# Routing each block of tokens as it comes, four expert tiles beside the last routing, and forget factors fetched by DMA

## The chip, the cores and the metric

The program runs on one core of one Trainium2 chip. The time is the device time of one execution in microseconds (us), the median of several runs. The engines are TensorE (PE in the profile), VectorE (DVE), ScalarE (ACT), GpSimd (POOL) and the queue of SyncE (SP), which here only issues DMAs. They run side by side and wait for each other on semaphores.

## What is computed

An mLSTM-like recurrence over 768 steps for 4 x 8 heads of width 40, a dense feed-forward of 3072 tokens (320 to 2048 and back, squared ReLU), and a top-1 mixture of 8 experts (320 to 1024 and back), all in float32:

```python
m_new = np.maximum(f_gate[:, :, t] + m, i_gate[:, :, t])
f_stab = np.exp(f_gate[:, :, t] + m - m_new)      # the forget factor of step t
...
x = attn_out.transpose(0, 2, 1, 3).reshape(3072, 320)
h = np.maximum(x @ w_in, 0.0); x = (h * h) @ w_out
logits = x @ w_gate
expert_idx = np.argmax(logits, axis=1)
gate_w = softmax(logits)[np.arange(N), expert_idx]
for e in range(8):
    xe = x[expert_idx == e]
    out[expert_idx == e] = gate_w * (np.maximum(xe @ w1[e], 0.0) @ w2[e])
```

With the inputs of seed 0 the experts 0 to 7 get 132, 536, 327, 98, 1008, 708, 95 and 168 tokens, which makes 28 tiles of at most 128 tokens (2, 5, 3, 1, 8, 6, 1, 2). Experts 4 and 5 have 737 and 462 tokens already after six of the eight blocks.

## The kernel before

Float32 products are made of float32r parts: every operand is split into a high part (a cast on ACT) and a low part (a subtraction), and three products are summed. The 3072 tokens are 24 tiles of 128, and three tiles make a block; there are 8 blocks. All five engines run the same nest of loops (`run_blocks`, `half`): three tiles alone, then block 0 beside the tiles of block 1, then a loop of three turns with two blocks each, then block 7 with no tile beside it. A block has 16 steps. In step f, PE does `first_product` (x by `w_in`, 128 columns of the hidden layer, eight matmuls), a part of `mix` of one tile (the recurrence, in six parts d = 0 to 5), and `second_product` of step f - 2. The order on each engine is the order of the code; nothing is reordered.

Names that the prediction uses:

- `forget8`, `forget`, `row_of`: for each tile POOL writes a 64 x 1024 operand (`forget8`), and PE multiplies it by ones (two matmuls of 512 columns in `mix`, d = 1) so that the forget factors stand in all 128 partitions of two PSUM banks; DVE scans them into `decay`. The score matmuls (d = 2) write one of these banks, so they wait for `decays`.
- `square` (DVE), `ghi` (ACT), `glo` (POOL): the hidden layer's square and its two parts, one each per step, in a ring of two.
- `copy_x2`, `x2`, `x2_rows`: ACT copies a finished block (three banks `bank_o`) to SBUF at step 2 of the next block. PE turns it (`turn_x2`), makes the logits in steps 12 to 14, DVE chooses (`top_of`, `choose`) and writes the gate weight (`gate`) at step 15, and SP stores the block to DRAM. There is one `x2` buffer, so the next copy waits for that store.
- After the last block: DVE turns all 3072 one-hot rows into positions and tables (`rank`, `slot_hot`, `place`, some 45 instructions), PE multiplies `place` by `slot_tok` to find which token stands in which row of which tile, and POOL gathers the 31 possible tiles (28 in use) of rows into `slot_rows` by 31 indirect DMAs.
- Expert phase, one tile ("slot") after the other, `slot(s)`: PE turns the rows of slot s + 1 (`ex_transpose_x`), does `ex_second(s - 1)`, turns the hidden layer (`ex_transpose_h(s)`), does `ex_first(s + 1)`. DVE copies rows from `slot_rows` into `ex_x` (`take_rows`), splits, and scales (`scale_y`). Experts go in the order 0 to 7. Weights of expert e + 2 replace those of e: SP loads into `raw`, ACT casts (`split_hi`), POOL subtracts (`split_lo`), six pieces each. After that POOL stores the finished slots of expert e in a burst of indirect DMAs (`store_slots`).

Of the kernel before, what the change touches and what calls it, by code (L numbers as in the profile page):

```python
# [37 lines left out]
def build(nc, q, k, v, i_gate, f_gate, o_gate, w_in, w_out, w_gate, w1, w2, out):  # L38
# [17 lines left out]
    SLOTS = TILES + E - 1  # L56
    FULL = TILES
    SW = SLOTS + SLOTS % 2
# [6 lines left out]
    GROUPS = [1, 1, 2, 3] + [4] * 6  # L65
    assert sum(GROUPS) == SLOTS
    PART = TILES // 4
# [3 lines left out]
    x2_rows = nc.dram_tensor("x2_rows", (T, DM + 1), F32, kind="Internal").ap()  # L71
# [15 lines left out]
    def region(*tensors):  # L87
# [6 lines left out]
    (slot_rows,), tables_at = at(slots_at, ("slot_rows", (P, SLOTS, DM + 1), F32))  # L94
# [27 lines left out]
    (forget8, forget, row_of), end = at(  # L122
        raw_at, ("forget8", (P, H, P), F32R), ("forget", (2 * B * H, S), F32R), ("row_of", (2 * B * H, NC, B * H), F32))
# [22 lines left out]

    keep, thresh, col_id = region(
        ("keep", (P, E, TILES), F32), ("thresh", (P, E, TILES), F32), ("col_id", (P, P), F32))

    (slot_id, tok_id, one_e, rank, begins, begin, cnt, upto, base, ntile, send, sbegin, past), end = at(  # L150
# [13 lines left out]
        ("ex_x", (P, 3 * P), F32))  # L164
    assert end <= x2_end
    (hT_hi, hT_lo), end = at(acts_at, ("hT_hi", (P, NF2, P), F32R), ("hT_lo", (P, NF2, P), F32R))
    assert end <= acts_at + 4 * (4 * BT * 2 + 2 * BT + 4 * BT + 2 * RING * BT)

    with ExitStack() as ctx:
        def bank(name):  # L170
# [57 lines left out]
        def nth(b, c):  # L228
            return b * NC + c
# [1128 lines left out]
```

## Time and profile before

| | us |
|---|---|
| median of 3 runs | 940.13 (938.29 to 941.99) |
| the profiled execution's own time | 942.17 |
| its span, first to last instruction | 940.4 |
| PE busy | 828.1 (88%) |
| DVE busy | 598.1 (64%) |
| POOL busy | 419.1 (45%) |
| ACT busy | 243.7 (26%) |
| mean granted TensorE clock | 0.928 |

The three parts of the span are: tiles alone to 60 us, the eight blocks to 592.5 us, routing and experts from there to the end. In the last part the busy shares are lower than in the middle one. A busy share of PE is an average over parts with different limits, so each part is read by itself.

### The profile page before, as it was taken

Reading aid. Unit: us, or ns where it says so; the run is one execution under the profiler, and the core shown is the slowest. Engines: PE = TensorE matmul, PEld = TensorE weight load, DVE = VectorE, ACT = ScalarE, POOL = GpSimd, SP = SyncE. Lnnn points to the kernel's source line nnn. Section 1 sums busy time; section 2 is a strip of 40 time slices with the busy share of each in tenths; the row PEclk is TensorE's granted clock in tenths of the full one; section 3 lists DMA queues with packets and bytes.
Section 4 is the critical chain, followed back from the end, with each engine's and each line's share of the span. In section 5 each row is a group of like instructions: output and inputs, shape, how many; then the busy total and the mean of one; then the engine's idle time right before and its main releaser. Section 6 shows DMA issues by size and latency. Waiting matters only on the chain.

```text
span 940.4 us, 17294 instructions
## 1 busy us (share of the span) xinstructions
PE 828.1 (88%) x5373; PEld 777.0 (83%) x5374; DVE 598.1 (64%) x1072; ACT 243.7 (26%) x564; POOL 419.1 (45%) x369
## 2 busy tenths in 40 slices
PE   7779999999989999989999999456589879987984
PEld 6678899999989999989999999344488769977974
DVE  6858866676656677666677532652477677684763
ACT  3233333333233333333233354301102130020110
POOL 4347644344333444234344276557614672053161
PEclk9869999999989999989999999658699999997998
DMA  9444232222222222222220422245422442032000
GB/s 177 84 83 90 30 47 39 29 51 29 29 52 29 29 51 29 30 51 29 29 50 1 124 72 74 68 112 162 109 63 67 139 133 84 0 92 86 0 35 19
DMA packets 121691, 58.87 MB, mean 63 GB/s; under 512 B 102575, under 2 KB 115887, under 8 KB 121616
## 3 DMA queue, kind: packets, MB, share of 16 engines
q1 hardware_dynamic: 118784, 48.92, 24.7%
q0 software_dynamic: 2832, 9.03, 3.2%
q8 instruction: 37, 0.61, 0.3%
q14 instruction: 38, 0.31, 0.1%
HBM read 50.06 MB, written 8.53 MB: 62 GB/s over the span
## 4 chain that ended last, share of the span: by engine, by line
PE 64%; DVE 17%; issue 8%; another core or an unknown queue 5%; DMA 2%; ACT 1%; DVEq 1%; POOL 1%; SPq 0%; ACTq 0%; POOLq 0%
PE bank_h L1066 15%; PE bank_o L1202 14%; PE bank_o L1308 10%; PE bank_b L1136 4%; PE bank_h L1283 4%; DVE state L870 2%; PE bank_c L1128 2%; DVE hT_hi L1021 2%; PE bank_h L1287 2%; PE bank_c L1141 2%; DMA x_rows<-x 2%; DVE ex_x L997 1%; PE bank_a L1147 1%; PE bank_h L1184 1%
## 5 line engine op out<-in xcount | busy, mean ns | idle before, releaser
L517 POOL TENSOR_TENSOR g_lo<-g,g_hi 128x384 fp32r<-128x384 f32 x128 | 130.7, 1023 | 254.1 <-ACT g_hi L603 254.0
L471 POOL TENSOR_TENSOR expert_w<-raw,expert_w 128x1024 fp32r<-128x1024 f32 (+2 forms) x48 | 105.0, 2211 | 152.3 <-ACT expert_w L571 150.3
L603 ACT CAST g_hi<-g 128x384 fp32r<-128x384 f32 x128 | 65.9, 515 | 283.7 <-DVE g L754 275.6
L1202 PE MATMUL bank_o<-wout_hi,g_hi 128*128 128x320 f32 x384 | 129.2, 337 | 2.5 <-ACT x L610 1.6
L1202 PE MATMUL bank_o<-wout_hi,g_lo 128*128 128x320 f32 x384 | 120.4, 314 | 0.0
L1202 PE MATMUL bank_o<-wout_lo,g_hi 128*128 128x320 f32 x384 | 120.4, 314 | 0.0
L1308 PE MATMUL bank_o<-expert_w,hT_hi 128*128 x448 | 111.1, 337 | 4.1 <-DVE hT_lo L1023 3.6
L571 ACT CAST expert_w<-raw 128x1024 fp32r<-128x1024 f32 (+2 forms) x48 | 44.0, 975 | 268.6 <-PE bank_h L1287 149.7
L754 DVE TENSOR_TENSOR g<-relu 128x384 f32<-128x384 f32 x128 | 79.8, 623 | 46.1 <-ACT relu L651 39.1
L1308 PEld LDWEIGHTS bank_o<-expert_w,hT_hi 128*128 128x128 f32 x448 | 82.4, 208 | 6.2 <-issue 5.6
L1202 PEld LDWEIGHTS bank_o<-wout_hi,g_hi 128*128 128x128 f32 x384 | 73.7, 192 | 7.3 <-issue 2.8
L1029 DVE TENSOR_SCALAR slot_rows<-bank_o,slot_rows 128x320 f32 x28 | 15.4, 551 | 94.1 <-PE bank_o L1308 52.1
L1202 PEld LDWEIGHTS bank_o<-wout_lo,g_hi 128*128 128x128 f32 x384 | 74.0, 193 | 0.9
L1202 PEld LDWEIGHTS bank_o<-wout_hi,g_lo 128*128 128x128 f32 x384 | 73.8, 192 | 0.0
L1308 PE MATMUL bank_o<-expert_w,hT_lo 128*128 x224 | 73.8, 329 | 0.0
L1066 PE MATMUL bank_h<-xT_hi,win_hi 128*128 128x384 f32 x256 | 68.2, 348 | 3.9 <-ACT relu L651 2.4
L1066 PE MATMUL bank_h<-xT_hi,win_lo 128*128 128x384 f32 x256 | 67.3, 344 | 0.0
L1066 PE MATMUL bank_h<-xT_lo,win_hi 128*128 128x384 f32 x256 | 66.3, 340 | 0.0
L651 ACT ACTIVATE relu<-bank_h 128x384 f32<-128x384 f32 x128 | 63.3, 495 | 7.7 <-PE bank_h L1066 7.5
L484 POOL TENSOR_TENSOR forget<-forget,row_of 64x1024 fp32r<-64x1024 f32 x24 | 49.6, 2066 | 9.1 <-DVE forget L746 9.1
L809 DVE RECIPROCAL osig<-osig 128x320 f32<-128x320 f32 x24 | 51.7, 2153 | 0.8
L1066 PEld LDWEIGHTS bank_h<-xT_hi,win_hi 128*128 128x128 f32 x256 | 43.8, 193 | 6.2 <-ACT relu L651 4.0
(246 smaller groups left out, 1830.1 us busy)
## 6 DMA issues: line engine op xcount, KB each, us to landing
raw<-in_moe_w_dram SPq DMA_DIRECT2D x16, 512.0 KB, 3.5
raw<-in_moe_w_dram SPq DMA_DIRECT2D x16, 480.0 KB, 3.7
raw<-in_moe_w_dram SPq DMA_DIRECT2D x16, 256.0 KB, 3.9
x_rows<-x SPq DMA_DIRECT2D x8, 481.5 KB, 3.4
q_in<-in_q_dram SPq DMA_DIRECT2D x24, 160.0 KB, 3.2
k_in<-in_k_dram SPq DMA_DIRECT2D x24, 160.0 KB, 3.9
v_in<-in_v_dram SPq DMA_DIRECT2D x24, 160.0 KB, 4.3
o_in<-in_o_gate_dram SPq DMA_DIRECT2D x24, 160.0 KB, 4.0
```

What stands on the lines that cost most here:

```text
L471: pool.tensor_tensor(lo, raw[0:rows, slot, 0:cols], hi[0:rows].bitcast(F32), ALU.subtract).then_inc(lo_split, 1)
L484: pool.tensor_tensor(forget8[0:2 * B * H, :, :], forget[:, c * P:(c + 1) * P].bitcast(F32).unsqueeze(1).to_broadcast([2 * B * H, H, P]), r ...
L517: pool.tensor_tensor(g_lo[:, r, :], g[:, s, :], g_hi[:, r, :].bitcast(F32), ALU.subtract).then_inc(glo_ready, 1)
L571: act.copy(hi, raw[:, slot, 0:cols]).then_inc(hi_split, 1)
L603: act.copy(g_hi[:, r, :], g[:, s, :]).then_inc(ghi_ready, 1)
L651: act.activation(relu[:, step % 2, :], bank_h[step % 2][:, 0:BT], ACT.Relu).then_inc(relu_ready, 1)
L754: dve.tensor_tensor(g[:, s, :], relu[:, s, :], relu[:, s, :], ALU.mult).then_inc(g_ready, 1)
L809: dve.reciprocal(osig[:, :, :], osig[:, :, :]).then_inc(osig_steps, 1)
L1066: ins = pe.matmul(dst, a, z, start=(n == 0), stop=(n == len(pairs) - 1))
L1136: ins = pe.matmul(bank_b[:, h * DV:(h + 1) * DV], probs[:, h % 2, h // 2 * P:(h // 2 + 1) * P], vw[:, par, h, :], start=True, stop=True)
L1202: ins = pe.matmul(bank_o[j][:, 0:DM], part[:, r, t], w[:, f, :], start=(f == 0 and n == 0), stop=(f == NF - 1 and n == 2))
L1308: ins = pe.matmul(bank_o[0][:, 0:DM], part[:, c, :], weights(e, col, DM), start=(c == 0 and n == 0), stop=(c == NF2 - 1 and n == 2))
```

## The change

- **Forget factors.** `f_row` is stored once to DRAM (`forget_rows`); SP then loads for each tile 2 x 4 heads x 128 values into all 128 partitions (two DMAs of 256 KB). POOL's `forget8`, PE's two matmuls and their banks are gone, and the score matmuls no longer wait for `decays`. At the start SP waits for `f_row` before it issues the loads of the feed-forward weights.
- **Ranks per block.** `x2` has two buffers, and its rows hold the 320 values, the last 64 again, the gate weight and the token's number (386 words). At step 1 of each block PE ranks the block before the last among the tokens of its expert (`rank`, four matmuls with 80 columns in all), ACT copies the ranks, DVE makes row numbers (`destine`, five instructions at step 2), and at step 4 POOL scatters the three tiles of that block by three indirect DMAs into `regions`, one region of DRAM for each expert. SP's store of each block is gone.
- **Last block.** DVE sorts the experts by their tokens up to then (`order_experts`, eleven instructions at step 1). Block 6 is turned, chosen, ranked and scattered within block 7.
- **Four early slots.** Two tiles of each of the two largest experts are done from blocks 0 to 6 while block 7 is turned, chosen, ranked, counted (`count_last`, some 27 instructions) and scattered.
- **Plain loads.** SP loads each slot's rows from its region by two plain DMAs (128 x 1536 bytes and 128 x 8 bytes), with two buffers `ex_x`. The 31 gathers and DVE's `take_rows` are gone. Rows behind a region's last token are filled from a table (`pad`): four stores before the early slots, eight (one for each expert, each with a register load ahead of it) after `count_last` began.
- **Experts** go in the order of their size at that time: 4, 5, 1, 2, 7, 0, 6, 3, with 6, 4, 5, 3, 2, 2, 1, 1 slots left after the early ones. From the third on, ACT issues the weight loads, between its casts.

PE in block 0, `mix` d = 1 of a tile, before (L1066 is `first_product`, L1118 the broadcast of the forget factors, L1128 the scores):

```order
L1066 MATMUL bank_h<-xT_rest,win_hi 128x384
L1066 MATMUL bank_h<-xT_rest,win_lo 128x384
L1118 MATMUL bank_a<-forget_72,ones 128x512
L1118 MATMUL bank_b<-forget_72,ones 128x512
L1066 MATMUL bank_h<-xT_hi,win_hi 128x384 x2
```

In the changed kernel the two rows of L1118 are gone and nothing stands in their place; the same rows are missing for each of the 24 tiles.

PE after the last `second_product` (L1202), before: L1232 turns block 7, L1238 makes its logits, L1244 to L1251 route all tokens, L1264 turns the first slot's rows, L1283 begins `ex_first(0)`:

```order
L1202 MATMUL bank_o<-wout_hi,g_lo 128x320
L1232 MATMUL bank_a<-ident,x_91 128x128 x3
L1232 MATMUL bank_b<-ident,x_91 128x128 x3
L1232 MATMUL bank_c<-ident,x_91 128x128 x3
L1238 MATMUL bank_h<-wg,x2T 128x8 x9
L1244 MATMUL bank_b<-hot,ones 128x192
L1246 MATMUL bank_a<-hot,after 128x192
L1251 MATMUL bank_c<-slot_tok,place 128x32 x24
L1258 TENSOR_LOAD more_i
L1258 ISA x2
L1264 MATMUL bank_c<-ident,ex_x 128x128 x3
```

And now, from the last `second_product` (L1377) on: L1432 and L1436 are `ex_first`, L1330 turns block 7, L1413 a slot's rows, L1446 the hidden layer:

```order
L1377 MATMUL bank_o<-wout_hi,g_lo 128x320
L1432 MATMUL bank_h<-expert_w,ex_part_88 128x512 x2
L1432 MATMUL bank_h<-expert_w,ex_part_90 128x512 x2
L1432 MATMUL bank_h<-expert_w,ex_rest 128x512
L1432 MATMUL bank_h<-expert_w,ex_part_88 128x512 x2
L1432 MATMUL bank_h<-expert_w,ex_part_90 128x512 x2
L1432 MATMUL bank_h<-expert_w,ex_rest 128x512
L1436 MATMUL bank_h<-expert_w,ex_part_88 128x512 x4
L1436 MATMUL bank_h<-expert_w,ex_rest 128x512 x2
L1330 MATMUL bank_o<-ident,x_98 128x128 x9
L1413 MATMUL bank_c<-ident,ex_x_89 128x128 x3
L1446 MATMUL bank_a<-ident,ex_h 128x128 x4
```

Expert work stands where the engine had only routing work, and the 24 matmuls of L1251 are gone.

DVE in the loop over slots, before (L997 is `take_rows`, L1014 the ReLU, L1003 to L1007 the split):

```order
L997 ISA
L997 TENSOR_SCALAR ex_x<-slot_rows 128x320
L997 ISA
L997 TENSOR_SCALAR ex_x<-slot_rows 128x64
L1012 ISA
L1014 TENSOR_SCALAR ex_h<-bank_h 128x512
L1012 REGISTER_ALU
L1014 TENSOR_SCALAR ex_h<-bank_h 128x512
L1003 CAST ex_hi<-bank_c 128x256
```

And now (L1147 the ReLU, L1136 the split):

```order
L1195 ISA
L1147 TENSOR_SCALAR ex_h<-bank_h 128x512
L1145 REGISTER_ALU
L1147 TENSOR_SCALAR ex_h<-bank_h 128x512
L1134 REGISTER_ALU
L1136 CAST ex_part_88<-bank_c 128x256
```

The copy ahead of the ReLU is gone; every instruction that is left in the loop reads PSUM.

The diff, cut to its core:

```diff
@@ SP
+            def load_forget(b, c):
+                n = nth(b, c)
+                need(sp, decays, (n - 1) * 2)
+                rows = forget_rows.rearrange("(b a s) (c t) -> s c b a t", a=HB, s=2, t=P)
+                for s in range(2):
+                    piece = rows[s, c, b] if static(b) else ...
+                    sp.dma_start(forget_bc[c % 2][:, s, :].rearrange("p (a t) -> p a t", t=P),
+                                 piece.partition_broadcast(P)).then_inc(forget_in[c % 2], 16)
...
             load_tile(0, 0)
             load_tile(0, 1)
+            sp.wait_ge(gate_dve, 7)
+            sp.dma_start(forget_rows, f_row[:, :]).then_inc(forget_stored, 16)
+            sp.wait_ge(forget_stored, 16)
+            load_forget(0, 0)
+            load_forget(0, 1)
             for n in range(FIRST_PIECES):
                 load_ffn(n)
...
-            for n, size in enumerate(GROUPS):
-                sp.wait_ge(gathered[n], 16 * size)
-                sp.sem_inc(rows_ready, size)
...
+            sp.wait_ge(early_padded, 64)
+            sp.wait_ge(x2_stored, STORED * BLOCKS)
+            for s in range(EARLY):
+                row = sp.value_load(early_at_i[0:1, s // 2:s // 2 + 1], ...)
+                need(sp, ex_xT, s - 1)
+                load_slot(s, s % 2, row + s % 2 * P)
...
+            sp.wait_ge(last_counted, 1)
+            for e in range(E):
+                pad_rows(last_rows_i, e, 1, last_padded)
+            sp.wait_ge(routed, 1)
+            last_slot = sp.value_load(more_i[0:1, 0:1], ...) + (FULL - 1)
+            sp.wait_ge(last_padded, 16 * E)
+            sp.wait_ge(x2_stored, STORED * (BLOCKS + 1))
@@ POOL
+            def scatter(par):
+                for j in range(TB):
+                    pool.indirect_dma_start(out=regions, out_offset=bass.IndirectOffsetOnAxis(ap=dest_i[:, j:j + 1], axis=0),
+                                            in_=x2[:, par, j, :], in_offset=None, ...).then_inc(x2_stored, 16)
...
-                            pool.tensor_tensor(forget8[0:2 * B * H, :, :], forget[:, c * P:(c + 1) * P]..., row_of[...]...,
-                                               ALU.mult).then_inc(forget8_ready, 1)
...
                         glo(m, step - 1)
+                        if step == SCATTER_AT and later:
+                            scatter(1 - block_par(tiles))
+                        if tiles is None and step == 12:
+                            pool.wait_ge(dest_ready, BLOCKS)
+                            scatter(0)
...
-            for group, size in enumerate(GROUPS):
-                for _ in range(size):
-                    pool.indirect_dma_start(out=slot_rows[:, s, :], out_offset=None, in_=x2_rows, ...)
@@ ACT
+                act.copy(x2[:, par, j, DM:GATE], bank_o[j][:, 2 * P:DM])
+                act.copy(x2[:, par, j, 0:DM], bank_o[j][:, 0:DM]).then_inc(x2_copied, 1)
@@ DVE
             relu_h(2)
+            take_ranks(2, bank_o[2])
+            destine(BLOCKS + 1)
+            split_x(3)
+            scale_y(1)
+            count_last()
+            split_h(2)
+            dve.wait_ge(routed, 1)
@@ PE
-                        pe.matmul(dst[:, :], ones[:, :], forget8[:, s::2, :], start=True, stop=True).then_inc(forget_bc, 1)
...
+            ex_first(0, 0)
+            turn_block(2, last, 1, bank_o)
+            ex_transpose_x(1, 1, 0)
+            ex_transpose_h(0)
+            ex_first(1, 0)
+            block_logits(2, bank_o[1])
+            slot(1, 1, 0, 0, 1)
+            block_ranks(last, bank_o[2])
+            slot(2, 0, 1, 0, 1)
+            ex_second(2, 1)
+            pe.wait_ge(routed, 1)
```

## Rows read from the trace of the kernel before

**Rows 1.** Busy time by windows: length, then PE, PEld, DVE, ACT, POOL, clock, DMA.

```profile
455.00:530.00 75.00, 74.02 (x544) 71.58 (x543) 53.36 (x93) 24.55 (x68) 30.44 (x32) 1.00 0.25 55
```

**Rows 2.** Timeline of PE in one block: start, length, instruction.

```profile
187.92 0.73 PE L1184 MATMUL bank_h<-wg,x2T 128*128 128x8 f32 x6
188.51 1.10 PE L1147 MATMUL bank_a<-vw,kw 128*128 128x82 f32 x8
...
199.25 0.39 PE L1118 MATMUL bank_a<-forget,ones 128*128 128x512 f32 x1
...
199.71 0.31 PE L1202 MATMUL bank_o<-wout_hi,g_hi 128*128 128x320 f32 x1
```

**Rows 3.** Timeline where the loop turns back; in brackets idle time and releaser.

```profile
269.24 0.56 DVE L754 TENSOR_TENSOR g<-relu 128x384 f32<-128x384 f32 x1 [3.25 <-issue]
...
270.99 1.07 ACT L610 COPY x<-bank_o 128x320 f32<-128x320 f32 x3
...
272.78 0.58 PE L1128 MATMUL bank_c<-qT,kT 40*128 40x128 f32 x1 [2.64 <-DVE decay L797]
```

**Rows 4.** Timeline of DVE at the start.

```profile
10.33 0.06 DVE L730 MEMSET f_row<- 64x6 f32 x1
...
16.62 1.22 DVE L797 TENSOR_TENSOR_SCAN decay<-bank_a,ident 128x512 f32<-128x512 f32 x1 [2.61 <-PE bank_a L1118]
```

**Rows 5.** Timeline of block 7, POOL and PE.

```profile
583.80 1.00 POOL L517 TENSOR_TENSOR g_lo<-g,g_hi 128x384 fp32r<-128x384 f32 x1 [2.37 <-ACT g_hi L603]
...
587.71 0.31 PE L1202 MATMUL bank_o<-wout_hi,g_hi 128*128 128x320 f32 x1
```

**Rows 6.** Timeline of PE from the last block to the first expert matmul.

```profile
592.21 0.31 PE L1202 MATMUL bank_o<-wout_hi,g_lo 128*128 128x320 f32 x1
...
626.78 1.22 PE L1283 MATMUL bank_h<-expert_w,ex_hi 128*128 x2 [1.75 <-DVE ex_rest L1007]
```

**Rows 7.** Timeline of all engines in the second slot.

```profile
649.50 0.39 PE L1283 MATMUL bank_h<-expert_w,ex_hi 128*128 x1 [1.49 <-issue]
...
663.22 1.00 POOL L535 DMA_INDIRECT slot_rows<-x_rows,from_i  x1 [0.30 <-issue]
...
665.69 0.58 PE L1287 MATMUL bank_h<-expert_w,ex_rest 128*128 x1 [1.50 <-issue]
667.47 0.55 DVE L1029 TENSOR_SCALAR slot_rows<-bank_o,slot_rows 128x320 f32 x1 [22.93 <-remote]
```

**Rows 8.** Timeline of PE in the third slot, four eighths of `ex_second`.

```profile
675.31 0.46 PE L1308 MATMUL bank_o<-expert_w,hT_hi 128*128 x2
...
677.07 0.60 PE L1297 MATMUL bank_a<-ident,ex_h 128*128 128x128 f32 x4
```

**Rows 9.** Timeline of PE, `ex_transpose_x` of slots 5, 6 and 27 (23 such rows).

```profile
694.56 0.49 PE L1264 MATMUL bank_c<-ident,ex_x 128*128 128x128 f32 x3
702.92 0.49 PE L1264 MATMUL bank_c<-ident,ex_x 128*128 128x128 f32 x3
...
908.95 0.55 PE L1264 MATMUL bank_c<-ident,ex_x 128*128 128x128 f32 x3 [2.71 <-DVE ex_x L997]
```

**Rows 10.** Timeline without PE around slots 20 and 21.

```profile
842.03 3.81 POOL L471 TENSOR_TENSOR expert_w<-raw,expert_w 128x960 fp32r<-128x960 f32 x2
842.10 3.80 DVE L997 TENSOR_SCALAR ex_x<-slot_rows 128x320 f32 x2
...
855.06 0.99 POOL L551 DMA_INDIRECT out_dram<-slot_rows,to_i  x1 [0.30 <-issue]
857.61 0.55 DVE L1029 TENSOR_SCALAR slot_rows<-bank_o,slot_rows 128x320 f32 x1 [9.22 <-remote]
```

**Rows 11.** One line's instructions: engine's queue, operation, ns min/median/max.

```profile
L1258 PEldq TENSOR_LOAD <-more_i x1: 497/497/497, 619.6 to 619.6; - x1
```

**Rows 12.** DMA issues: out<-in, queue, count, KB each, median us to landing.

```profile
x_rows<-x SPq DMA_DIRECT2D x8, 481.5 KB, 3.4
```

**Rows 13.** Timeline of DVE in the routing, one of its small instructions.

```profile
610.26 0.18 DVE L947 TENSOR_SCALAR low_i<-pos_i 128x24 int32<-128x24 int32 x1
```

More of the change, by code:

```diff
@@ new lines, in _, with pad_rows @@
+            sp.wait_ge(ordered, 1)
+            expert = expert_labelled(sp, 0)
+            for n in range(NEP):
+                load_expert_piece(sp, 0, n, expert)
+            expert = expert_labelled(sp, 1)
+            for n in range(2):
+                load_expert_piece(sp, 1, n, expert)
+            def pad_rows(rows_i, e, times, done):
+                row = sp.value_load(rows_i[0:1, e:e + 1], min_val=0, max_val=E * REGION - 2 * P)
+                for n in range(times):
+                    sp.dma_start(regions[bass.ds(row + n * P, P), :], pad[:, :]).then_inc(done, 16)
@@ L696, in _ @@
[L696 to L707 removed]
+            expert = expert_labelled(act, 2)
@@ L879, in half @@
                         mix(tiles[0], tiles[1] + j, d)
-                    if prev and step == CHOOSE_AT:
+                    if tiles is None and step == 1:
+                        order_experts()
+                    if prev and step == RANKS_AT + 1:
+                        destine(m)
+                    if prev and tiles is not None and step == CHOOSE_AT:
                         dve.wait_ge(logits_copied, (m - 1) * TB + TB)
+                        top_of(m - 1)
+                    if tiles is None and step == 6:
+                        take_logits(1, bank_a)
                         top_of(m - 1)
@@ L1310, in ex_second @@
                 ins.then_inc(slot_done, 1)
-            ex_transpose_x(0)
-            def slot(s, first=False, last=False):
-                e_before = None if first else expert_of(s - 1)
-                e_next = None if last else expert_of(s + 1)
-                if not last:
-                    ex_transpose_x(s + 1)
-                if not first:
-                    ex_second(s - 1, e_before)
-                ex_transpose_h(s)
-                if not last:
-                    ex_first(s + 1, e_next)
@@ L1326, in _, with slot @@
-            ex_first(0, expert_of(0))
-            slot(0, first=True)
-            with pe.Fori(1, FULL - 1) as s:
-                slot(s)
-            with pe.Fori(FULL - 1, SLOTS - 1) as s:
-                with pe.If(s < last_slot):
-                    slot(s)
-            slot(last_slot, last=True)
+            def slot(s, par, turn, e_before, e_next):
+                ex_transpose_x(s + 1, 1 - par, turn + par)
+                ex_second(s - 1, e_before)
+                ex_transpose_h(s)
+                ex_first(s + 1, e_next)
@@ new lines, in next_slot @@
+            def next_slot(turn, par):
+                s = turn * 2 + par
+                slot(s, par, turn, expert_of(s - 1), expert_of(s + 1))
+            last = BLOCKS - 1
+            second_product(last, NF - 2)
+            ex_transpose_x(0, 0, 0)
+            second_product(last, NF - 1, True)
+            pe.wait_ge(relu_ready, BLOCKS * NF)
+            ex_first(0, 0)
[3 more added lines that the diff above has]
+            ex_first(1, 0)
```

734 lines of the change are left out of this document (411 added, 323 removed).

## The prediction

> **What bounds the kernel now.** I read the page's busy shares first, then windows of 75 us, then the timeline of each place where PE's share falls. The kernel has three parts. In the blocks PE is the bound: 74.0 of 75 us busy at full clock [rows 1]. What is taken from PE there is gained one for one, what is taken from others is not, except where the loop turns back: DVE stands 3.25 us in "issue" and PE then waits 2.64 us for `decay` [rows 3]. From the last FFN matmul, 592.5 us, to the first expert matmul, 626.8 us, PE has only routing work, and the chain runs on DVE's small instructions, the permutation matmuls and a gather [rows 6]. In the expert part a slot takes 8.36 us when nothing is late (702.92 - 694.56), but slots 5 to 27 take (908.95 - 694.56) / 22 = 9.74 us [rows 9], and slot 1 is far worse: PE gets out one matmul in 1.4 to 2.1 us from 649.5 to 665.7 and DVE stands still for 22.93 us, while POOL issues its gathers back to back; both run again 1 to 4 us after the last gather, issued at 663.22 [rows 7].
>
> **The change part by part.** The sum is made against the profiled execution's own time, 942.2 us, which is 2.0 above the median of the three runs; I take the same difference off the median, 940.1.
>
> *Forget factors, in the blocks.* The two matmuls of L1118 take 0.46 us of PE (199.25 to 199.71, the next matmul) [rows 2]. 21 of the 24 tiles lie beside blocks where PE is the bound: -9.7 us. The three first tiles wait for DVE, so nothing there. POOL's freed time is not on the path. The DMAs that come instead: tile n's loads go out when `kw` of tile n - 2 is ready, at step 2 of that tile, eight steps before tile n begins, and a step takes (592.5 - 60) / 128 = 4.2 us (eight blocks of 16 steps between the times given with the profile): 33 us ahead. Two of 256 KB against a 481 KB DMA that lands in 3.4 us [rows 12] are hidden by some 30 us of cover. If that cover were gone they would cost about 4 us a tile.
>
> *Forget factors, at the start.* `f_row` is final at 10.39 us and the first scan began at 16.62 [rows 4]. Now: a store of 96 KB, then two loads of 256 KB, each about 3.4 us to landing by [rows 12], plus a microsecond for issues: 18 us, so the scan is 1.5 us late; but the score matmuls no longer stand between scan and product, which gives about as much back. I take 0; bounds -1.5 and +4 (the loads queue behind those of the second tile). The Trainium skill, DMA: Bandwidth & Descriptors, section Anatomy of one DMA, gives about 2.0 us plus bytes over 436 GB/s; by that the two loads land 0.8 us sooner and the term would be -1. The weights of the feed-forward, which SP now issues after that, are wanted only when the tiles alone are well under way, 60 us long in all; nothing for them.
>
> *Ranks per block.* Four small matmuls; six of 8 columns advance PE by 0.59 us (187.92 to 188.51) [rows 2], so 0.4 us in each of seven blocks: +2.8. DVE's `destine` (five instructions of 0.18 us and their semaphores, 1.3 us) stands ahead of `square(2)`, the three scatters (1.0 us each with 0.3 between, as the gathers [rows 7]) ahead of `glo(4)`. In block 7, where steps are shortest, `glo` of step 13 is done at 584.8 and read at 587.71 [rows 5]: 2.9 us of cover, against which the scatter, 3.9 us, comes after a `glo` already done. In the others a step is longer and so is the cover. What is late next after that would be `second_product`. I take 0 for blocks 1 to 6, and +1.5 for block 7, where `order_experts` (eleven small instructions, 2.5 us) stands ahead of `square(1)`; bounds 0 and +10 together.
>
> *x2's second buffer and the scores' wait.* The wait of `copy_x2` for the store reaches PE only with tenths. At the two turns of the loop the scores lose their 2.64 us wait [rows 3], but right behind them `second_product(0)` waits for `copy_x2`, which ended at 272.06 and gets three short copies more. That leaves about 1 us a turn: -2; bounds 0 and -10 (also the slow clock behind the wait).
>
> *From the last FFN matmul to slot 5.* Before: 592.5 to 694.56 [rows 6, 9], 102 us. Now PE does in this stretch five `ex_first`, three `ex_second` and the transposes: five slots' work less two `ex_second` of 3.5 us (677.07 - 675.31 is half of one) [rows 8]: 5 x 8.36 - 7.0 = 34.8. With block 7's transposes, logits and ranks, some 31 small passes of 0.1 us or a little more [rows 2], 3.5: 38.3. Waits: DVE's ReLU, `take_turned` and split stand between `ex_first(0)` and `ex_first(1)`, nine instructions; I take 3.5, between 2 and 6; `count_last`, some 27 instructions of 0.18 us with 0.03 between [rows 13], a few longer, 6 us, of which PE's own work covers 1.5: 4.5, since `split_h(2)` is queued behind it and `ex_second(2)` waits for that. Then slot 4's rows: eight pads, each with a register load of 0.50 us [rows 11] and about as much again for its checks and the DMA's issue, 9 to 10 us, start when `count_last` starts; then `routed`, two more register loads, 3.4 us to landing [rows 12]. That ends about 5.5 us after PE could go on. All in all 38.3 + 13.5 = 52 us: -50. This holds only if the 20 us of [rows 7] go with the 31 gathers; bounds -62 and -25.
>
> *Slots 5 to 27.* 214.4 us now, 22 x 8.36 = 184 without waits: 30 us are lost [rows 9]. Where: at each change of expert `take_rows`, which reads and writes SBUF, takes 3.80 us beside POOL's split of 3.81 us, and ends with it, and PE waits; and once DVE stood 9.22 us behind a burst of eight stores [rows 10]. `take_rows` is gone. The bursts of stores are not (6, 4, 5, 3, 2, 2, 1, 1), so I keep 7 of the 30: -23; bounds -30 and -10. Weights: with one-slot experts 26 and 27 last, POOL needs some 12 us for an expert's six pieces (two in 3.81 [rows 10]) and two slots' time, 16.7 us, lie between a buffer's release and its use, as before with experts 6 and 7: 0. ACT now issues the loads only after its last cast of the expert before; at the two-slot experts that leaves some 3 us of cover.
>
> *Sum:* -9.7 + 0 + 2.8 + 1.5 - 2 - 50 - 23 = -80.4; 942.2 - 80.4 = 861.8, and for the median 859.7. I predict **860**.
>
> **The rivals.**
>
> *The stall of slot 1 stays.* It fell on the first pass through the slot loop, code that PE and DVE had not run yet. For it: the rows say "issue" and a 3 us stall also stands where the long loop turns [rows 3]. Against: DVE's second stall, 9.22 us, came in a loop long in use and also ended with a burst of POOL's DMAs [rows 10]. If it stays, about 22 us come back: 882. The Trainium skill, Runtime: NRT & Kernel Launch, section Instruction fetch mechanics, says that a taken branch outside the window at hand forces a fetch; the changed tail has more loops and branches, so by that rule this rival gains.
>
> *All waits go.* `count_last` and the pads are covered, the bursts of six cost nothing, the turns of the loop lose wait and slow clock: 10 + 7 + 8 less: 835.
>
> *Weights become the bound.* If ACT's loads and POOL's splits and stores queue up, each of the last four experts waits up to 4 us: 876.
>
> *Slower.* The broadcast loads read the same 2 KB of DRAM 128 times. If one tile's pair took more than the 30 us of cover plus 80 / 21 = 3.8 us, each tile would stall PE and all would be given back; at 40 us a pair it would be 21 x 6 more than that: about 986, slower. The rows have nothing of this kind; a plain 481 KB DMA takes 3.4 us [rows 12], a tenth.
>
> **How the numbers follow.** Forecast 0.60, stall stays 0.13, all waits go 0.14, weights 0.08, slower 0.04, no change 0.01 (gains and new waits cancel by chance). The first's own range is 846 to 874. For 8 in 10 I take 838 to 884: it leaves out half of "all waits go", the slower cases and a little of the first's flanks. Within 0.5%, 935.4 to 944.8, is what a measurement cannot tell from no change. Faster 0.95, same 0.01, slower 0.04.
>
> **What would show it.** In the blocks, windows of 75 us with PE at 74, and each block with three tiles shorter by 1.4 - 0.4 = 1.0 us; no wait of DVE's scan on `forget_bc`. Right behind block 7 a stretch with expert matmuls and PE over 70% busy, a wait of `ex_second(2)` on DVE of 3 to 6 us and one for slot 4's rows of about 5. Slot distances of 8.4 us also where experts change. Wrong would be: single matmuls at 1.4 us distance marked "issue" in the tail; PE waiting for `expert_w` of POOL; a gap in front of `decay` in each tile; scatters that delay `g_lo`.

## The result and the profile after

| | us |
|---|---|
| changed kernel, median of 4 runs | 847.12 (843.38 to 850.04) |
| kernel before, 4 runs | 939.21 (935.12 to 941.99) |
| ratio | 0.902, 95% interval 0.8963 to 0.9078 |
| profiled execution after: own time, span | 849.91, 848.0 |
| its mean granted TensorE clock | 0.960 (before 0.928) |

The change is faster by 92 us; 80 were forecast. The two profiled executions differ by 940.4 - 848.0 = 92.4 us of span, and that is laid out here by stages. A stage runs from one matmul's start to another's: the first `xT_hi,win_hi` matmul of block 0 and of block 7, the end of the last FFN matmul, the `ex_transpose_x` of the slots 5 and 27. A second profile of the changed kernel (experiment 9) has 60.9, 460.9, 57.0, 51.3, 187.7 and 31.3 us. The start, which no experiment alters, varies most: 57.4 to 62.2 us over all runs.

| stage | before | after | difference | forecast |
|---|---|---|---|---|
| start and tiles alone | 60.0 | 59.7 | -0.2 | 0 |
| blocks 0 to 6 | 481.2 | 461.2 | -20.1 | -9.7 + 2.4 - 2 = -9.3 |
| block 7 | 51.3 | 57.2 | +5.9 | +0.4 + 1.5 = +1.9 |
| to slot 5 | 102.0 | 50.9 | -51.1 | -50 |
| slots 5 to 27 | 214.4 | 187.6 | -26.7 | -23 |
| from there to the end | 31.4 | 31.4 | 0 | 0 |

Busy time by windows (length, PE, PEld, DVE, ACT, POOL, clock, DMA) of the changed kernel: one stretch of blocks, as in [rows 1], one behind a turn of the loop, and the tail.

```profile
455.00:530.00 75.00, 74.54 (x535) 72.53 (x535) 53.90 (x119) 29.32 (x85) 30.37 (x32) 1.00 0.12 26
...
399.00:404.00 5.00, 5.00 (x41) 4.60 (x40) 4.80 (x6) 2.23 (x9) 2.67 (x4) 1.00 0.15 27
...
568.00:572.00 4.00, 3.85 (x15) 3.85 (x16) 3.46 (x1) 0.30 (x1) 3.24 (x3) 0.57 0.24 63
...
612.00:616.00 4.00, 4.00 (x19) 4.00 (x19) 2.19 (x4) 0.00 (x0) 0.00 (x0) 0.60 0.56 192
616.00:621.40 5.40, 1.05 (x7) 0.79 (x5) 0.00 (x0) 0.00 (x0) 0.00 (x0) 0.82 0.25 76
621.40:626.40 5.00, 4.92 (x17) 4.05 (x18) 3.87 (x9) 0.00 (x0) 0.98 (x1) 0.50 0.35 79
...
720.00:780.00 60.00, 60.00 (x361) 54.34 (x360) 40.59 (x79) 10.06 (x12) 30.71 (x20) 1.00 0.48 141
```

PE is 74.5 of 75 us busy in the blocks and 60 of 60 in the slots. What is left stands mainly in three places: the start, block 7 and the handover to slot 4.

**The turn of the loop.** The same place as [rows 3], one turn later, in the changed kernel's timeline:

```profile
397.08 0.56 DVE L838 TENSOR_TENSOR g<-relu 128x384 f32<-128x384 f32 x1 [3.00 <-issue]
397.55 3.11 DVE L967 TENSOR_TENSOR_SCAN decay<-forget_bc,ident 128x512 f32<-128x512 f32 x2
...
399.84 0.49 ACT L690 COPY x<-bank_o 128x320 f32<-128x320 f32 x1
...
400.08 0.37 PE L1267 MATMUL bank_c<-qT,kT 40*128 40x128 f32 x1
...
401.17 0.42 PE L1377 MATMUL bank_o<-wout_hi,g_hi 128*128 128x320 f32 x1
```

DVE still stands 3.00 us in "issue", but PE no longer waits behind it, neither for `decay` nor for the copies of x2, which end at 400.3, and its clock stays at 1.00 (the window 399 to 404). Before, PE ran there at the lower level after its wait; this is the kernel before, same columns:

```profile
269.00:274.00 5.00, 2.36 (x17) 2.04 (x17) 3.06 (x4) 2.23 (x6) 1.08 (x2) 0.83 0.01 4
274.00:279.00 5.00, 5.00 (x23) 4.78 (x22) 4.31 (x6) 0.90 (x2) 1.99 (x3) 0.50 0.51 80
```

The first four steps of the block behind a turn took 21.1 and 21.4 us; now 15.5 each, as in block 1, which has no turn ahead of it (15.5 in both kernels).

DVE also comes to the turn earlier. One of its instructions ahead of it, in the kernel before beside POOL's product for the forget factors, and in the changed kernel (other line numbers):

```profile
261.46 2.31 POOL L484 TENSOR_TENSOR forget<-forget,row_of 64x1024 fp32r<-64x1024 f32 x1
261.93 1.87 DVE L768 TENSOR_TENSOR logit_sums<-logit_sums,top_logit 128x24 f32<-128x24 f32 x1
```

```profile
261.56 0.71 DVE L852 TENSOR_TENSOR logit_sums<-logit_sums,top_logit 128x24 f32<-128x24 f32 x1
```

DVE's gap at the turn began 4.3 us after the start of the block before, 2.7 and 2.4 us after it now.

**Block 7.** POOL's scatters and `g_lo`, then PE and DVE behind them:

```profile
563.51 0.99 POOL L540 DMA_INDIRECT regions<-x,dest_i  x1 [0.16 <-issue]
...
566.09 0.98 POOL L540 DMA_INDIRECT regions<-x,dest_i  x1 [0.30 <-issue]
567.08 1.01 POOL L598 TENSOR_TENSOR g_lo<-g,g_hi 128x384 fp32r<-128x384 f32 x1
...
568.15 0.44 PE L1377 MATMUL bank_o<-wout_hi,g_hi 128*128 128x320 f32 x1 [1.77 <-POOL g_lo L598]
...
568.20 3.46 DVE L838 TENSOR_TENSOR g<-relu 128x384 f32<-128x384 f32 x1 [4.10 <-POOL g_lo L598]
```

Three scatters stand ahead of `g_lo`, PE waits 1.77 us for it and then runs at a mean clock of 0.57 (568 to 572). This is what the prediction named as a sign that it was wrong.

**From the last FFN matmul to slot 5.** PE's waits between 575 and 630 us, grouped (total, times, longest), then `ex_transpose_x` of the slots 5, 6 and 27, which answer to [rows 9]:

```profile
PE bank_c L1413 <- DMA meta<-regions: 4.4, 1, 4.4
PE bank_o L1457 <- DVE hT_lo L1156: 2.9, 1, 2.9
PE bank_h L1432 <- DVE ex_rest L1140: 1.6, 1, 1.6
```

```profile
628.96 0.49 PE L1413 MATMUL bank_c<-ident,ex_x 128*128 128x128 f32 x3
637.40 0.49 PE L1413 MATMUL bank_c<-ident,ex_x 128*128 128x128 f32 x3
...
816.61 0.49 PE L1413 MATMUL bank_c<-ident,ex_x 128*128 128x128 f32 x3
```

These are the three waits of the forecast: for slot 4's rows 4.4 (5.5 said), for DVE's split behind `count_last` 2.9 (4.5), between the first two slots 1.6 (3.5). Slot distances are 8.4 to 8.7 us but for one of 10.1, behind six stores in a row, and nothing of [rows 7] is left: no matmul stands alone in "issue".

### The profile page after: what moved, and what is told of

The parts are those of the page before. It is cut to its first block, busy times and chain, and to the rows that moved or that the text cites. A ratio compares the mean times of both kernels' runs of the same rounds, so it can differ in the third digit from the quotient of the medians.

```text
span 848.0 us, 17409 instructions
## 1 busy us (share of the span) xinstructions
PE 798.2 (94%) x5334; PEld 759.0 (90%) x5335; DVE 565.3 (67%) x1075; ACT 243.4 (29%) x578; POOL 378.6 (45%) x346
## 4 chain that ended last, share of the span: by engine, by line
PE 61%; issue 18%; POOL 7%; DVE 4%; POOLq 3%; ACT 2%; DMA 2%; SPq 2%; DVEq 0%; ACTq 0%
PE bank_h L1213 20%; PE bank_o L1377 18%; POOL expert_w L547 5%; PE bank_b L1275 5%; PE bank_o L1457 2%; PE bank_c L1280 2%; PE bank_c L1267 2%; PE bank_a L1286 2%; PE bank_h L1432 1%; PE bank_h L1359 1%; PE bank_a L1255 1%; POOLq L630 1%; PE bank_b L1255 1%; DVE decay L967 1%; PE bank_c L1294 1%
## 5 line engine op out<-in xcount | busy, mean ns | idle before, releaser
L598 POOL TENSOR_TENSOR g_lo<-g,g_hi 128x384 fp32r<-128x384 f32 x128 | 138.5, 1083 | 241.3 <-ACT g_hi L678 240.7
L1377 PE MATMUL bank_o<-wout_hi,g_hi 128*128 128x320 f32 x384 | 129.9, 338 | 6.4 <-POOL g_lo L598 6.1
L1377 PE MATMUL bank_o<-wout_hi,g_lo 128*128 128x320 f32 x384 | 120.3, 313 | 0.0
L1377 PE MATMUL bank_o<-wout_lo,g_hi 128*128 128x320 f32 x384 | 120.1, 313 | 0.0
L1457 PE MATMUL bank_o<-expert_w,hT_hi 128*128 (+1 forms) x448 | 103.9, 320 | 6.8 <-DVE hT_lo L1156 4.5
L838 DVE TENSOR_TENSOR g<-relu 128x384 f32<-128x384 f32 x128 | 82.1, 642 | 33.8 <-ACT relu L738 19.7
L1377 PEld LDWEIGHTS bank_o<-wout_hi,g_hi 128*128 128x128 f32 x384 | 73.5, 191 | 11.1 <-POOL g_lo L598 7.9
L1457 PEld LDWEIGHTS bank_o<-expert_w,hT_hi 128*128 128x128 f32 x448 | 76.2, 193 | 7.9 <-issue 7.9
L967 DVE TENSOR_TENSOR_SCAN decay<-forget_bc,ident 128x512 f32<-128x512 f32 x48 | 74.8, 1600 | 5.1 <-DMA forget_bc<-forget_rows 5.1
L1377 PEld LDWEIGHTS bank_o<-wout_lo,g_hi 128*128 128x128 f32 x384 | 73.7, 192 | 0.0
L1377 PEld LDWEIGHTS bank_o<-wout_hi,g_lo 128*128 128x128 f32 x384 | 73.7, 192 | 0.0
L1457 PE MATMUL bank_o<-expert_w,hT_lo 128*128 (+1 forms) x224 | 70.7, 315 | 0.1
L738 ACT ACTIVATE relu<-bank_h 128x384 f32<-128x384 f32 x128 | 63.4, 495 | 16.7 <-PE bank_h L1213 15.5
L1432 PE MATMUL bank_h<-expert_w,ex_part 128*128 (+1 forms) x224 | 64.2, 409 | 2.7 <-DVE ex_rest L1140 2.6
L1147 DVE TENSOR_SCALAR ex_h<-bank_h 128x512 f32<-128x512 f32 x56 | 36.1, 686 | 35.8 <-PE bank_h L1436 25.3
```

The source lines that it names most:

```text
L598: pool.tensor_tensor(g_lo[:, r, :], g[:, s, :], g_hi[:, r, :].bitcast(F32), ALU.subtract).then_inc(glo_ready, 1)
L738: act.activation(relu[:, step % 2, :], bank_h[step % 2][:, 0:BT], ACT.Relu).then_inc(relu_ready, 1)
L838: dve.tensor_tensor(g[:, s, :], relu[:, s, :], relu[:, s, :], ALU.mult).then_inc(g_ready, 1)
L967: dve.tensor_tensor_scan(decay[:, s, :], forget_bc[c % 2][:, s, :], ident4[:, :, :].rearrange("p h t -> p (h t)"), 0.0, ALU.mult, ALU.add) ...
L1377: ins = pe.matmul(bank_o[j][:, 0:DM], part[:, r, t], w[:, f, :], start=(f == 0 and n == 0), stop=(f == NF - 1 and n == 2))
L1432: pe.matmul(bank_h[n][:, :], x, weights(e, j * F2 + n * 512, 512), start=(i == 0), stop=False)
```

## The experiments

The text expected of each is the one on record. Each edit is made to the changed kernel. Medians were taken on three chips (the changed kernel itself gave 847.1 and 851.2), so stages of the profiles are compared first.

**1. The scores wait again.**

```diff
                     pe.wait_ge(kT_copied, n + 1)
+                    pe.wait_ge(decays, n * 2 + 2)
```

> The changed kernel with one thing undone: the score matmuls of every tile wait for both scans (decays) again. Theory 1 (that wait, and the slow clock which follows it, was what a turn of the loop cost): at both turns PE waits 2 to 3 us for decay, some 3 us at the lower clock follow, the four steps behind each turn take 21 us in place of 15.5, and the time is 10 to 12 us above that of the changed kernel. Theory 2 (my forecast: the second product right behind waits for the copies of x2 anyway, so the wait was worth 1 us a turn): 2 us above it.

Measured: 852.8 us. The four steps behind a turn take 16.3 and 16.4 us, with waits for `decay` of 0.67 and 0.83 us; blocks 0 to 6 take 466.4 (461.2), most of the rest in block 0, where PE waits twice for `decay`, 6.0 us together. Neither number fits: the wait alone is worth 0.8 us a turn, near the 1 us of my forecast, and yet 5.7 us a turn were gained. DVE is ready earlier than before, for other reasons (the lines on the turn above, and experiment 12).

**2. POOL's product back, for tiles 3 to 23.**

```diff
+                            pool.tensor_tensor(product[0:64, :, :], ident[0:64, :].unsqueeze(1).to_broadcast([64, H, P]),
+                                               in_fac[0:64, c, 0:H].unsqueeze(2).to_broadcast([64, H, P]), ALU.mult)
```

> The changed kernel with GpSimd given back one product of 64x1024 for each of the tiles 3 to 23, where the forget product stood; its result is not used, no matmul comes with it. Theory 1 (GpSimd's product slowed VectorE's update of state, and PE waited for that): the update (mean 453 ns now) takes about 835 ns again, the transposes of q wait for state in some 11 tiles, and the time is 4 to 5 us above that of the changed kernel. Theory 2 (my forecast: GpSimd's time is off the path): no wait on state, within 1 us of it.

Measured: 868.4 us, blocks 0 to 6 480.0 (+18.8). `state`'s update takes 679 ns (453 without, 835 before). PE's waits from 125 to 545 us, where the changed kernel has none on `g_lo` and none on `state`, and one place of POOL's timeline:

```profile
PE bank_o L1381 <- POOL g_lo L602: 8.8, 6, 2.3
...
PE bank_o L1381 <- ACT x L694: 2.0, 2, 1.1
PE bank_a L1259 <- DVE state L1047: 1.9, 6, 0.3
```

```profile
290.32 1.08 POOL L541 DMA_INDIRECT regions<-x,dest_i  x1 [0.15 <-issue]
...
293.98 1.92 POOL L561 TENSOR_TENSOR product<-ident,in_fac 64x1024 fp32r<-64x1024 f32 x1
295.83 1.08 POOL L565 TENSOR_TENSOR vw<-v_in,in_fac 128x328 f32<-128x328 f32 x1
296.88 1.95 POOL L602 TENSOR_TENSOR g_lo<-g,g_hi 128x384 fp32r<-128x384 f32 x2
```

Theory 2 falls. Theory 1 is right in kind (some of the waits on `state` come back), but the larger part is one that neither had: the product stands in one step with the three scatters, and `g_lo` is late by both. POOL's time that the forget factors set free is what the scatters now use. The two waits for ACT's copies stand at the two turns: with the product back, the copies of x2 are late there by 1 us.

**3. The two matmuls back, for tiles 3 to 23.**

```diff
+                if d == 1 and not (static(n) and n < 3):
+                    for _ in range(2):
+                        pe.matmul(bank_b[:, :], ones[:, :], win_hi[:, 0, 0:512], start=True, stop=True)
```

> The changed kernel with two matmuls of 512 columns per tile put back, for the tiles 3 to 23, at the step where the forget matmuls stood; their result is not used, and they wait only for the copies of q and k. Theory 1 (a matmul beside a block costs its own time): 21 x 0.46 = 9.7 us above the changed kernel, each block without a turn 1.4 us longer (66 in place of 64.6). Theory 2 (part of it is hidden in waits that PE has anyway): under 6 us.

Measured: 856.0 us, blocks 0 to 6 472.4 (+11.2); a block without a turn takes 66.0 us (64.6), as theory 1 said.

**4. A stand-in for `take_rows`, slots 5 on.** DVE copies 128 x 320 and 128 x 64 within `x2T` ahead of `relu_h(s)`; the transposes wait.

```diff
+                    ins = dve.tensor_scalar(x2T[:, 1 + j, ...][:, 0:cols], x2T[:, 0, ...][:, 0:cols], 1.0, None, ALU.mult)
...
+                    pe.wait_ge(ex_loaded, s - EARLY)
```

> The changed kernel with a stand-in for take_rows: before each slot from 5 on VectorE copies 128x320 and 128x64 within SBUF (data that nobody uses), where take_rows stood, and the slot's transposes wait for it. Theory 1 (the copy, slowed to 3.8 us beside GpSimd's splits, was what the slots 5 to 27 lost): the distance from slot 5's transposes to slot 27's, 187.7 us now, becomes 208 to 214. Theory 2 (the loss came of the gathers, the stores' bursts or the order of experts, and the copy alone is covered): 188 to 193.

Measured: 878.5 us; slots 5 to 27 take 225.8 us (187.6), above the 208 to 214 of theory 1. PE's waits from 625 to 855 us, and DVE and POOL at one change of expert:

```profile
PE bank_c L1426 <- DVE x2T L1170: 26.1, 12, 6.1
```

```profile
790.02 7.07 POOL L548 TENSOR_TENSOR expert_w<-raw,expert_w 128x1024 fp32r<-128x1024 f32 x3 [3.81 <-ACT expert_w L650]
790.86 3.94 DVE L1170 TENSOR_SCALAR x2T<-x2T 128x320 f32<-128x320 f32 x2
```

The pair of copies takes 3.94 us beside POOL's splits, and PE waits 26 us for it. It costs more here, 38 us, than the whole term had lost (26.7). That this is so because the experts of one or two slots now stand last, where POOL splits nearly without a pause, was not tested. The longest of PE's waits, 6.1 us, stands behind a burst of five stores, which holds DVE for 5.27 us ahead of the copies: the distance there is 14.8 us.

**5. Block 7's scatters one by one.**

```diff
-                        if tiles is None and step == 12:
+                        if tiles is None and step in (11, 12, 13):
```

> The changed kernel, but in block 7 the three scatters of block 6's rows are issued one each at GpSimd's steps 11, 12 and 13, each behind that step's glo, in place of all three at step 12. Theory 1 (the burst of three, 3.9 us, makes g_lo late; that and the lower clock behind it is most of what block 7 lost): the wait of 1.8 us on g_lo and the lower clock behind it go, block 7 takes 53 to 55 us in place of 57.2, and the time is 3 to 4 us under the changed kernel. Theory 2 (GpSimd has too much to do in block 7 as a whole, splits and scatters together): the same delay, in smaller pieces, less than 1 us gained.

Measured: 845.9 us; block 7 56.5 us (57.2), PE's waits on `g_lo` there 4.1 us in four pieces (3.4 in three). Theory 2. The runs that leave block 7 alone have 56.9 to 57.6 us there, so hardly anything was gained.

**6. The pads on two queues.**

```diff
-            for e in range(E):
+            for e in range(0, E, 2):
+            act.wait_ge(last_counted, 1)
+            for e in range(1, E, 2):       # on ACT's queue
```

> The changed kernel with four of the eight pads behind count_last issued by ScalarE's queue, which is idle then, and four by SyncE's. Theory 1 (slot 4's rows are late because eight pads of 1.2 us each stand ahead of their load on one queue): the load is issued 4 to 5 us sooner, PE's wait of 4.4 us for it and the lower clock behind it go, the stretch from the last matmul of block 7 to slot 5 takes 44 to 46 us in place of 50.9. Theory 2 (something else is as late, the landing of the pads or of the last scatter): 49 to 51.

Measured: 843.2 us; 48.0 us to slot 5 (50.9), between the theories: counted from the last FFN matmul, slot 4's load goes out 2.7 us earlier, but PE's wait for it falls only from 4.4 to 3.2, since the last pad now takes 3.6 us to land (2.3).

**7 and 8. Bursts of indirect DMAs.** 31 gathers into spare SBUF behind the early stores; then, apart, eight behind the splits of each of six experts, ahead of their stores, with POOL's loop over experts written out. The code shown is that of the 31.

```diff
             pool.wait_ge(routed, 1)
+            for n in range(31):
+                pool.indirect_dma_start(out=spare[n % 8], in_=w_out, in_offset=...(tok_id[:, n % 16:n % 16 + 1]) ...)
```

> The changed kernel with 31 gathers (128 rows of 1.28 KB each from a weight tensor into spare SBUF, nobody uses them) issued by GpSimd in one burst behind the first stores, while PE and VectorE are at slots 5 to 9 and enter the slot loop. Theory 1 (the burst starved the other engines in slot 1 of the kernel before): a stall of 10 to 25 us with matmuls 1.4 us or more apart, marked issue. Theory 2 (the stall was the first pass through new code alone): nothing but what the late stores and splits cost, 0 to 3 us.

> The changed kernel with eight more gathers of the same kind (10 us of GpSimd's issue) behind the splits of each of six experts, ahead of their stores, while PE and VectorE run in a slot loop long in use; GpSimd's loop over experts is written out. Theory 1 (a burst alone starves the others, wherever it stands): waits marked issue of 5 us or more at several of the six places, 20 us or more in all. Theory 2 (a burst hurts only when another engine fetches new code just then, or only after many transfers have piled up): under 5 us in all, but for weights that come late at the last one-slot experts.

Measured: 882.3 us with the 31, 915.1 with the eights; slots 5 to 27 take 220.8 and 233.2 us (187.6). With the 31 one distance of slots is 41.2 us. PE and DVE in it:

```profile
657.47 0.89 PE L1467 MATMUL bank_o<-expert_w,hT_hi 128*128 x2 [10.40 <-issue]
...
671.26 0.42 PE L1467 MATMUL bank_o<-expert_w,hT_lo 128*128 x1 [1.68 <-issue]
673.35 0.42 PE L1467 MATMUL bank_o<-expert_w,hT_hi 128*128 x1 [1.66 <-issue]
...
679.03 1.29 DVE L1157 TENSOR_SCALAR ex_h<-bank_h 128x512 f32<-128x512 f32 x2 [11.95 <-remote]
```

With the eights, four distances are 18.1 to 22.5 us, and from slot 27's transposes to the end, where the last two bursts stand, it takes 51.8 us (31.4), 5.8 us of it in waits for `expert_w`. The first of these places, a burst of eight gathers and six stores:

```profile
688.48 1.06 POOL L646 DMA_INDIRECT x<-in_moe_w_out_dram,tok_id  x1
...
697.71 1.01 POOL L646 DMA_INDIRECT x2T<-in_moe_w_out_dram,tok_id  x1 [0.30 <-issue]
...
699.90 0.31 PE L1467 MATMUL bank_o<-expert_w,hT_hi 128*128 x1 [1.02 <-issue]
...
704.21 0.69 DVE L1157 TENSOR_SCALAR ex_h<-bank_h 128x512 f32<-128x512 f32 x1 [10.82 <-remote]
...
705.52 0.98 POOL L615 DMA_INDIRECT out_dram<-y_rows,meta  x1 [0.30 <-issue]
```

Theory 1 both times, with the 31 above its range (one stall of 33 us, 10 to 25 said): it is the burst, in code new or long in use. PE is slow only from the eighth or ninth DMA on: none of its matmuls is late from 688.5 to 697.4; with the 31 it is slow 11 us after the burst's start. DVE stops sooner. Its ReLU begins 0.9 us after the instruction before it in a slot without a burst; here that would be 694.3, when the fifth DMA has just gone out, and it begins at 704.21. The changed kernel's own burst of six stores, which has the slot distance of 10.1 us, does the same in small; the first and the last store, and DVE's ReLU, due at 696.5:

```profile
690.93 1.00 POOL L614 DMA_INDIRECT out_dram<-y_rows,meta  x1 [0.15 <-issue]
...
697.37 0.98 POOL L614 DMA_INDIRECT out_dram<-y_rows,meta  x1 [0.30 <-issue]
699.83 1.29 DVE L1147 TENSOR_SCALAR ex_h<-bank_h 128x512 f32<-128x512 f32 x2 [4.26 <-remote]
```

**9. The changed kernel once more**, beside 10 to 12.

> The changed kernel as it is, beside the next kernels on the same chip: 843 to 850 us by every theory; what the others gain is read against it.

Measured: 851.2 us (847.1 to 851.6), ratio to before 0.9076.

**10. The late `g_lo` on DVE.**

```diff
+                    if tiles is None and step == 13:      # DVE; POOL leaves this one out
+                        dve.tensor_tensor(g_lo[:, r, :], g[:, r, :], g_hi[:, r, :].bitcast(F32), ALU.subtract).then_inc(glo_ready, 1)
```

> The changed kernel, but in block 7 the one g_lo that stands behind the three scatters on GpSimd is made by VectorE. Theory 1 (what block 7 loses is that one g_lo, late by the scatters): the wait of 1.8 us and the lower clock behind it go, block 7 takes 53.5 to 55 us in place of 57.2, and the time is 2.5 to 3.5 us under the changed kernel. Theory 2 (GpSimd stays late with the next g_lo and the splits, so that the wait moves to them): block 7 at 56 to 57 us.

Measured: 849.1 us; block 7 56.2 us, the waits on `g_lo` 3.6 us in four. Theory 2: the wait moves to the next `g_lo`, behind the next split.

**11. Together: 10, 6, and the pads' rows computed right behind `destine`.**

```diff
             destine(BLOCKS + 1)
+            dve.tensor_scalar(last_rows_i[:, :], next_row[:, :], float(AWAY), None, ALU.add).then_inc(last_counted, 1)
             split_x(3)
```

> The kernel before this one, with the pads on two queues and with their rows computed by VectorE right behind destine, ahead of slot 3's split and slot 1's scaling. If slot 4's load waits only for the pads: it is issued some 3 us sooner again than with the two queues alone, PE's wait for it (3.2 us there) goes, the stretch from the last matmul of block 7 to slot 5 takes 43 to 46 us, and the time is 6 to 9 us under the changed kernel. If it waits for the last scatter or for count_last: 47 to 48, and 4 to 6 us under it.

Measured: 839.1 us (837.9 to 844.5), ratio to before 0.8954 (0.8923 to 0.8985), 12 us under the changed kernel on the same chip by the medians, 6.6 by the spans profiled (its profiled execution is the slowest of its five); 44.2 us to slot 5, as said for the case that the load waits only for the pads. PE waits 1.1 us for slot 4's rows. Their load still goes out no sooner than 614.5, probably since the pads, the scatters and the stores now move at once: a pad issued at 608.28 is waited for until 613.6. This version beats both kernels.

**12. The scores' wait, the scans' wait for two matmuls, and the product, all back.** The edits of 1, 2 and 3, and:

```diff
+                        dve.wait_ge(spread, n - 2)     # the two matmuls of this tile
```

> The changed kernel with all that stood at a turn of the loop put back together: the scores wait for the scans, the scans wait for two matmuls, and GpSimd makes a product of 64x1024 per tile. The four steps behind a turn took 21.1 to 21.4 us before, 15.5 now, 16.3 with the scores' wait alone, 16.5 with the product alone, 16.0 with the matmuls alone. Theory 1 (the parts work together, VectorE comes too late for the scores by all of them): 19 to 21. Theory 2 (they only add up, and the rest is VectorE's second instruction fetch, which stood ahead of the scan and now lies beside it): 17.3 to 18.5, with no second gap marked issue ahead of the scans.

Measured: 889.0 us; the four steps behind the turns 19.3 and 18.0 us, one inside theory 1, one inside theory 2's range, with waits for `decay` of 1.75 and 1.94 us. The same four steps of block 1, without a turn, take 15.9, so a turn costs 3.4 and 2.0 us; 5.7 and 5.9 before. No second gap stands ahead of the scans. DVE comes to the turn nearly as late as before, its gap 3.9 and 4.3 us after the start of the block, and its instruction beside the product takes 1.87 us again:

```profile
277.42 1.87 DVE L857 TENSOR_TENSOR logit_sums<-logit_sums,top_logit 128x24 f32<-128x24 f32 x1
```

Blocks 0 to 6 take 500.0 us, 18.8 more than in the kernel before, which has a like product, the two matmuls and the waits. So the rest of the change, ranks, scatters and scans that read SBUF, would have made the blocks longer, had the forget factors stayed with POOL and PE.

## Why the prediction was right, and where it was not

- *Blocks are PE's.* Right: 74.5 of 75 us, and the two matmuls a tile cost their own time (experiment 3: 11.2 us for 21 tiles; 9.7 said). Block 1 became 1.4 us shorter, 1.0 said; the rest goes with a wait on `state`.
- *The start, 0.* Right, but not by its working: the scan began at 16.56 us, not at 18, since `f_row` was final at 9.16 in place of 10.39. The first two loads of forget factors landed in 3.2 and 3.8 us, all 48 in 4.5 in the median, none of them 0.8 us sooner than 3.4, as the prediction works out beside its sum.
- *"POOL's freed time is not on the path."* Wrong. PE's waits for DVE's `state`, 4.6 us in 11 tiles before, are gone (one of 0.7 us stands in the second profile); experiment 2 brings 1.9 us back of the 2.9 that stood in blocks 1 to 6. The same freed time covers the scatters: with the product back, blocks 0 to 6 take 18.8 us more. The price "0 for blocks 1 to 6" of the scatters was right only because of it.
- *The turns, -2 for both.* The step that failed: "right behind them `second_product(0)` waits for `copy_x2`". In the changed kernel the copies were not late; they are by 1 us where POOL's product is put back (experiment 2). Measured: -11.6 for both (21.14 + 21.42 - 15.49 - 15.50), which is PE's wait and the lower clock behind it (the windows above: 5 us at 0.50). The bound of -10 was passed. Shown as causes: the scores' wait, the matmuls and POOL's product together (experiment 12) give 3.4 and 2.0 of the 5.7 and 5.9 us; the product's part is that DVE comes to the turn 1.3 to 1.9 us later. The rest goes with DVE's second gap of 1.7 and 2.0 us ahead of the scan, which only the kernel before has; an instruction packet begins 0.16 us ahead of it (last section). Why this gap went is not settled; that the code lies otherwise is a guess.
- *Block 0.* Not priced: PE waits 4.6 us there on `g_lo` and `probs`, where it waited 2.2 on `x_tile` and `g_lo`, besides the waits on `state` and one of 1.4 us that both kernels have. The scans now read `forget_bc` from SBUF and take 1.6 us instead of 1.2 in the mean of all, up to 3.4 beside POOL's splits. The Trainium skill, SBUF — State Buffer, section SBUF: two separate sides, has it that a VectorE instruction with two SBUF inputs and a GpSimd instruction that reads SBUF lock each other out of one pair of ports; the trace agrees: with one input in PSUM no scan took over 1.23 us, beside POOL or not. The forecast should have asked this of every operand that moves from PSUM to SBUF.
- *Block 7, +1.5.* Under-sized, within its bounds: +5.5 besides the ranks. The cover of 2.9 us was held against the scatters alone; POOL also has a split of some 2.3 us in about every second step, and in experiments 5 and 10 the waits move but stay (4.1 and 3.6 us), which speaks for its whole load, not the order.
- *To slot 5, -50.* Right, -51.1, with its parts: 8.9 us of waits (13.5 said), some 4 us of lower clock (not said), and the rest, 38, PE's own work, as said.
- *The stall of slot 1 goes with the gathers.* Right, and shown by experiments 7 and 8: the rival "entry into new code" is out for it.
- *Slots 5 to 27, -23.* Mis-sized by the 7 us kept for bursts of stores; with at most six in a row they cost one distance of 10.1, 1.7 us. That `take_rows` was the rest is shown by experiment 4 in kind (in size it goes beyond the mark), and also that the two are not apart: with the copy back, a burst of five stores costs a distance of 14.8.
- *The rivals.* "All waits go" came in half: its 8 us of the turns and 4 of the 7 us of bursts. Of the 10 us of `count_last` and pads 7.3 stayed, part of which experiments 6 and 11 then won. Weights were no bound until the last expert (one wait of 2.3 us for `expert_w`). The forget DMAs stayed hidden: DVE waited for them once, 5.1 us, at the start. In *Slower* the sum at 40 us a pair is wrong: 21 x 6.2 us above the break-even, 940, is 1070, not 986.
- *The sum.* In the blocks -9.7 + 2.4 - 11.6 (turns) - 4.6 (`state`) + 2.4 (block 0) gives -21.1, and -20.1 was measured. That the whole came within 13 us of the forecast is in part luck, since its errors go both ways: 19 us more gained than said (turns 9.6, `state` 4.6, slots 3.7, to slot 5 1.1) and 6 less (block 7 4.0, block 0 2.4).

## What to carry to other kernels

Price a freed engine by what stands behind it in its queue and by the ports that it shares, not only by its waits: a product of 2 us a tile on an engine that nobody seemed to wait for cost 18.8 us for 21 tiles when it was put back. A wait of 2.64 us on the bound engine cost 5.7, since the clock fell behind it. Space indirect DMAs out (bursts of three to five cost PE nothing in the changed kernel, six cost 1.7 us, and eleven to fourteen cost 10 to 14 us in experiment 8), and give rows that go to one tile plain loads.

## What the runs showed of the hardware

- **A burst of indirect DMAs from POOL stops the other engines.** At one DMA per 1.3 us, DVE starts nothing more from about the fifth on, and stands for most of the rest of the burst; from the eighth or ninth on PE gets out one matmul in 1.4 to 2.1 us and once none for 10.4 us (experiments 7 and 8, and [rows 7, 10] before). Six stores in the changed kernel already held DVE 3.3 us beyond its time. Through what is open: matmuls stand in "issue", DVE in waits for semaphores.
- **A turn of a long loop costs DVE a stall, and sometimes two.** The DMA view of 1 us around the start of the second gap of the kernel before, 269.5 to 270.5, holds one packet:

```profile
q14 instruction: 1, 0.01, 3.4%
```

  The first gap (3.25 us) holds one too. In the changed kernel one falls into the first gap and the next beside the scan (397 to 399), where DVE has no gap. The Trainium skill, Runtime: NRT & Kernel Launch, section Instruction fetch mechanics, says that a taken branch out of the window forces a fetch before the engine goes on; the first gap agrees, and lasts 3.0 to 3.25 us here.
- **DVE's copies within SBUF wait out POOL's instructions.** Two copies, 0.5 us together where nothing is beside them, take 3.94 us beside POOL's splits, as 3.80 before [rows 10]. In experiment 4 the two copies end at 792.55 and 794.80, POOL's splits beside them at 792.37 and 794.75.
- **Landing times under load:** the last pad of 193 KB lands in 2.3 us when all come from one queue, in 3.6 from two queues, in 5.3 from two queues with the scatters and stores beside them.
